# Combine transposes moved to the second slot product, a weight slot loaded in halves, maximum and exponentials in parts, eight output buffers

## The chip, the core and the metric

The kernel runs on one core of a Trainium2 chip. The metric is the device time of one execution in microseconds; the median of three runs counts. TensorE multiplies matrices from SBUF into eight PSUM banks, VectorE (DVE), ScalarE (ACT) and GpSimd (POOL) work elementwise, and SyncE (SP) issues transfers between HBM and SBUF. The engines run on their own and wait for each other only through semaphores.

## The reference

Three stages follow each other, all in float32.

1. Attention over 4 batches and 8 heads, 576 positions of width 64, causal in a window of 128, with a bias that grows with the distance. Its output is x, 2304 rows (tokens) of 512.
2. A mixture of four experts: `out += p[:, e] * (relu(x @ w1[e]) @ w2[e])`, hidden width 1024.
3. A slot mixture, which is the stage that the change touches:

```python
logits = x @ phi                            # 2304 x 32 slots
d = exp(logits - logits.max(0)); d /= d.sum(0) + 1e-9     # over the tokens
slot_input = d.T @ x                        # 8 experts x 4 slots x 512
slot_out[e] = relu(slot_input[e] @ w1[e]) @ w2[e]         # 512 -> 1024 -> 512
c = exp(logits - logits.max(1)); c /= c.sum(1) + 1e-9     # over the slots
return c @ slot_out
```

## The kernel before

Each engine has its own program, written out in order, and the programs meet in semaphores. Attention and the four experts run in three passes over the tokens (attention of the next pass lies among the expert products of this one). The accumulator `acc` holds all 2304 tokens as NT = 18 tiles of 128 tokens by 512. When the last expert is done the tail begins, the stage of the third step of the reference.

**Logits.** TensorE transposes the 18 tiles of `acc` (x_transposes). ScalarE copies the even tiles and VectorE the odd ones from PSUM to three `xTl` buffers of two tiles. TensorE multiplies each pair with `phi` (logits_t), ScalarE copies the result of up to four tiles to `lt_sb` (lgT_copy), TensorE transposes it back (logits, L1521), and VectorE reduces it to `lg` (group_logits, L1195). The groups are LOG_G = 4, 4, 4, 4, 2 tiles.

**Dispatch weights.** VectorE takes the maximum of `lg` over all tiles (L1210, `tmax`), TensorE transposes it (L1545), VectorE finishes it (L1212) and spreads it on a diagonal (L1214), TensorE broadcasts it (L1549). VectorE subtracts (L1216, `dsh`), ScalarE takes the exponential (L991), TensorE multiplies `dsh` with `acc`, 18 tiles (L1554), and VectorE sums `dsh` (L1224). `keep_warm(n)` (L1292) is n transposes whose result nobody reads. In the same time the combine weights are made from `lg`: maximum, subtraction, exponential (L993), sum, reciprocal, product. They are split into a high and a low part in `c_parts` (s_chi, s_clo).

**Slot experts.** Their weights, 32 MB, come as 16 groups of 2 MB: groups 0 to 7 for the first product, 8 to 15 for the second. Eleven slots in SBUF hold them in the order of `SLOTS`; the groups from 11 on reuse the first slots as the first product leaves them (semaphore s_e1). Many slots lie over tensors that are dead by then: `slot_logit` (group 9) over the xTl and lt_sb buffers, `slot_acc` (group 10) over the first eight tiles of `acc`, and `h2`, `slot_hi` and `slot_out` lie over `slot_x`. The first three groups are loaded by GpSimd during the last pass, all others by SP in order, each behind one wait: slot_logit waits for the last logits (s_lg), slot_acc for the eighth tile of L1554 (s_acc_free). Group 15 comes in two halves (L605, L606).

The first product (L1572) multiplies groups 0 to 7 into two banks. After each of the groups 1 to 5 TensorE transposes one group of combine weights (combine_transposes, L1529, 18 transposes in all), and ScalarE copies them to `cT` (L975). ScalarE then applies relu (`h2`, L1005), TensorE transposes h2 (L1588), VectorE copies it to `h2T` (L1268), which GpSimd has cleared (L782). `h2T` lies over the first part of `c_parts`, so that the clearing waits for the last combine transposes (s_ct). The second product (L1599) multiplies groups 8 to 15, and `slot_hi` and `slot_out` hold its result.

**Output.** For each tile TensorE multiplies `cT` with `slot_out` (L1612) into one of four banks; ScalarE copies the even tiles (L1014) and VectorE the odd ones (L1282) to `o_sb`, four buffers of two tiles in `slot_w2`; SP stores each pair (L611, 512 KB). The fifth pair and later ones wait until the store that used their buffer has landed (s_out).

Of the kernel before, what the change touches and what calls it, by code (L numbers as in the profile page):

```python
# [16 lines left out]
def build(nc, q_t, k_t, v_n, probs, w1, w2, phi, m2w1, m2w2, out):  # L17
# [68 lines left out]
    LOG_G = [4, 4, 4, 4, 2]  # L86
    assert sum(LOG_G) == NT

    ctx = ExitStack()
    with ctx:  # L90
# [29 lines left out]
        with region():  # L120
            c_parts = sb("c_parts", [P, NT, P], F32R)
        h2T = sb("h2T", [P, 2, 8, P])
        sb("acc_pad", [P, NT * (D - P) - D - 2 * 8 * P - 4096])
# [65 lines left out]
        sb("after_w1", [P, 4 * 1024 - F - 2 * D])  # L189
        slot_h = sb("slot_h", [P, 4, 1024])  # L190
        with region():

            xTl = [sb(f"xTl{i}", [P, KD, 2 * P]) for i in range(3)]
            lt_sb = [sb(f"lt_sb{i}", [P, 512]) for i in range(2)]
# [9 lines left out]
        dsh = sb("dsh", [P, NT, NS])  # L204
        sTp = sb("sTp", [P, KD, E2, NS])
# [10 lines left out]
        o_sb = [slot_w2[:, i, :].rearrange("p (t d) -> p t d", t=2) for i in range(4)]  # L216
# [50 lines left out]
        s_gm = sem("s_gm")  # L267
        s_lg = sem("s_lg")
# [32 lines left out]
        s_out = [sem(f"s_out{i}") for i in range(4)]  # L301
# [159 lines left out]
        SLOTS = slot_early + [slot_w0, slot_w1, slot_xT, slot_x, slot_w2, slot_h, slot_logit, slot_acc]  # L461
# [36 lines left out]
        def _(sp):  # L498
# [88 lines left out]
            for n in range(EARLY, len(GROUPS)):  # L587
                slot = group_slot(n)
                if n >= len(SLOTS):
                    sp.wait_ge(s_e1, n - len(SLOTS) + 1)  # L590
                elif slot is slot_w0:
                    sp.wait_ge(s_mm1, FROM + NPROD * (ALL_UNITS - 1))
                elif slot is slot_w1:
                    sp.wait_ge(s_mm1, FROM + NPROD * ALL_UNITS)
                elif slot is slot_w2:
                    sp.wait_ge(s_mm2, FROM + NTP * ALL_UNITS)
                elif slot is slot_logit:
                    sp.wait_ge(s_lg, 5)
                elif slot is slot_acc:
                    sp.wait_ge(s_acc_free, 1)  # L600
                if n < 15:
                    sp.dma_start(*group_load(n)).then_inc(s_ws[n], 16)
                else:
                    dst, src = group_load(n)
                    sp.dma_start(dst[:, :, 0:D], src[:, :, 0:D]).then_inc(s_ws[n], 16)  # L605
                    sp.dma_start(dst[:, :, D:F], src[:, :, D:F]).then_inc(s_last, 16)  # L606
            for g in range(NT // 2):
# [4 lines left out]
                             o_sb[g % 4]).then_inc(s_out[g % 4], 16)  # L612
            for i in range(4):
                sp.wait_ge(s_out[i], 16 * len(range(i, NT // 2, 4)))
# [3 lines left out]
        def _(pool):  # L618
# [160 lines left out]
            pool.memset(ones[:, :], 1.0).then_inc(s_cz, 1)  # L779
            pool.memset(sTp[:, :, :, :], 0.0).then_inc(s_cz, 1)  # L780
            pool.wait_ge(s_ct, 5)
# [4 lines left out]
        def _(act):  # L786
# [192 lines left out]
            for t in range(0, NT, 2):  # L979
                act.wait_ge(s_xt, t + 1)  # L980
                if t >= 6:
                    act.wait_ge(s_lt, t // 2 - 2)
                act.activation(xTl[t // 2 % 3][:, :, 0:P],
# [6 lines left out]
            act.wait_ge(s_dd, 1)  # L990
            act.activation(dsh[:, :, :], dsh[:, :, :], ACT.Exp).then_inc(s_de, 1)  # L991
# [9 lines left out]
            for g in range(5):  # L1001
                cT_copy(g)
            for c in range(2):
                act.wait_ge(s_hid, c + 1)
                act.activation(h2[:, c * 512:(c + 1) * 512], ps_e1[c][:, :], ACT.Relu).then_inc(s_h2, 1)  # L1005
            act.wait_ge(s_part, 3)
# [3 lines left out]
            for t in range(0, NT, 2):  # L1010
                act.wait_ge(s_y, t + 1)
                if t >= 8:
                    act.wait_ge(s_out[t // 2 % 4], 16 * (t // 8))
                act.activation(o_sb[t // 2 % 4][:, 0, :], ps_out[t % 4][:, :], ACT.Copy).then_inc(s_ya, 1)  # L1014
# [3 lines left out]
        def _(dve):  # L1018
# [180 lines left out]
            for t in range(1, NT, 2):  # L1199
                dve.wait_ge(s_xt, t + 1)  # L1200
                if t >= 6:
                    dve.wait_ge(s_lt, t // 2 - 2)
                dve.tensor_copy(xTl[t // 2 % 3][:, :, P:2 * P],
                                ps_x[t % 2][:, :].rearrange("p (k c) -> p k c", k=KD)).then_inc(s_xtd, 1)
                if t % 4 == 1 and t >= 9:
                    group_logits(t // 4 - 2)
            group_logits(3)
            group_logits(4)
            dve.wait_ge(s_lgc, 5)
            dve.reduce_max(tmax[:, :], lg[:, :, :].rearrange("p t s -> p s t"), axis=AX.X).then_inc(s_gm, 1)  # L1210
# [5 lines left out]
            dve.tensor_tensor(dsh[:, :, :], lg[:, :, :],  # L1216
                              ps_gb[:, 0:NS].unsqueeze(1).broadcast_to([P, NT, NS]),
                              ALU.subtract).then_inc(s_dd, 1)
# [4 lines left out]
            dve.wait_ge(s_de, 1)  # L1223
# [54 lines left out]
            for t in range(1, NT, 2):  # L1278
                dve.wait_ge(s_y, t + 1)
                if t >= 8:  # L1280
                    dve.wait_ge(s_out[t // 2 % 4], 16 * (t // 8))
                dve.tensor_copy(o_sb[t // 2 % 4][:, 1, :], ps_out[t % 4][:, :]).then_inc(s_yd, 1)  # L1282
# [3 lines left out]
        def _(pe):  # L1286
# [215 lines left out]
            def logits_t(m):  # L1502
# [6 lines left out]
                for k in range(KD):  # L1509
                    ins = pe.matmul(ps_lt[g % 2][k * NS:(k + 1) * NS, c0:c0 + 2 * P], phi_sb[:, k, :],  # L1510
                                    xTl[m % 3][:, k, :], start=True, stop=True, skip_group_check=True)
# [39 lines left out]
            pe.wait_ge(s_de, 1)  # L1551
            for t in range(NT):
                g = t % 4
# [13 lines left out]
            for n in range(8):  # L1567
# [11 lines left out]
                if n == 1:  # L1579
                    pe.wait_ge(s_chi, 2)  # L1580
                    pe.wait_ge(s_clo, 1)
                if 1 <= n < 6:
                    combine_transposes(n - 1)
# [8 lines left out]
            for n in range(8, 16):  # L1592
                _, r, k = GROUPS[n]
                pe.wait_ge(s_ws[n], 16)
# [44 lines left out]
```

## Time and profile before

| | us |
|---|---|
| median of three runs | 985.5 |
| lowest, highest | 984.19, 986.63 |
| the profiled execution, its time | 986.28 |
| its span, first to last instruction | 984.4 |
| of it the tail, from the first tile transposes at 903.36 | 81.0 |

The profile is of one execution, which took 986.28 us; every duration below comes from it. Times in the rows are microseconds from the start of the span unless they are marked ns. PE is TensorE, PEclk its granted clock as a share of full speed. A DMA share is the mean busy share of the core's 16 DMA engines, and "landing" is the time from the issue of a transfer to its end. In the chain each piece is the work that the next one waited for.

### The profile page before, as it was taken

What the parts mean: (1) busy time and instruction counts of PE and PEld (TensorE: products, weight loads), DVE (VectorE), ACT (ScalarE), POOL (GpSimd) and SP (SyncE); (2) the same over time, 40 slices, a digit from 0 to 9 for tenths busy, and PEclk for the clock granted to TensorE, in tenths of its full rate; (3) what the DMA queues carried; (4) which work ended last, traced back from release to release, by engine and by line L of the source; (5) the groups of instructions that cost most, each with busy time, mean ns of one, the idle gap of its engine ahead of it and who ended that gap; (6) DMA issues with size and microseconds to landing.
All of it is one profiled execution on the core that took longest, in us unless ns stands there. A gap on an engine that the chain in (4) does not pass through costs nothing.

```text
span 984.4 us, 18544 instructions
## 1 busy us (share of the span) xinstructions
PE 953.0 (97%) x6077; PEld 790.7 (80%) x6077; DVE 567.0 (58%) x1097; ACT 463.9 (47%) x1022; POOL 637.9 (65%) x570
## 2 busy tenths in 40 slices
PE   8899999999999999999999999999999999999896
PEld 5578888888888888888888888878889989897532
DVE  4645565565565685665565565755665656555602
ACT  5776544544544664444454454554344444332312
POOL 4786667567669797666666677896867666651000
PEclk9899999999999999999999999999999999999998
DMA  8634314213213223223223221127212222137896
GB/s 255 189 94 133 90 44 131 89 54 121 89 64 112 90 65 112 91 68 107 89 78 97 89 86 44 47 87 298 86 43 85 65 63 85 44 125 284 339 381 239
DMA packets 86404, 116.92 MB, mean 119 GB/s; under 512 B 6208, under 2 KB 56896, under 8 KB 86352
## 3 DMA queue, kind: packets, MB, share of 16 engines
q1 hardware_dynamic: 84736, 109.89, 34.3%
q0 software_dynamic: 1616, 6.36, 1.6%
q8 instruction: 30, 0.49, 0.2%
q14 instruction: 22, 0.18, 0.1%
HBM read 111.51 MB, written 4.72 MB: 118 GB/s over the span
## 4 chain that ended last, share of the span: by engine, by line
PE 82%; POOL 4%; issue 3%; DVE 3%; ACT 3%; DMA 1%; DVEq 0%; POOLq 0%; ACTq 0%; SPq 0%
PE banks L1435 37%; PE banks L1416 31%; PE banks L1359 3%; PE banks L1311 2%; PE banks L1572 1%; PE banks L1599 1%; POOL h_lo L688 1%; PE banks L1333 1%; DVE w_lo L1098 1%; PE banks L1380 1%; ACT pr L796 1%; PE banks L1335 1%; POOL ws_lo L679 1%; DMA out<-slot_w 1%; PE banks L1498 1%
## 5 line engine op out<-in xcount | busy, mean ns | idle before, releaser
L1126 DVE SCALAR_TENSOR_TENSOR acc<-banks,prob,acc 128x512 f32<-128x512 f32 x288 | 215.4, 748 | 194.0 <-PE banks L1435 193.8
L1435 PE MATMUL banks<-w_hi,h_lo 128*128 128x512 f32 x576 | 228.8, 397 | 0.0
L1435 PE MATMUL banks<-w_hi,h_hi 128*128 128x512 f32 x576 | 226.5, 393 | 1.8 <-POOL h_lo L688 1.8
L1435 PE MATMUL banks<-w_lo,h_hi 128*128 128x512 f32 x576 | 227.9, 396 | 0.0
L688 POOL TENSOR_TENSOR h_lo<-c,h_hi 128x384 fp32r<-128x384 f32 x141 | 147.5, 1062 | 104.9 <-ACT c L883 104.8
L881 ACT ACTIVATE h_hi<-c 128x384 fp32r<-128x384 f32 x141 | 73.1, 518 | 152.3 <-PE banks L1435 95.8
L679 POOL TENSOR_TENSOR ws_lo<-w_sum,ws_hi 128x1024 fp32r<-128x1024 f32 x47 | 115.5, 2457 | 42.0 <-ACT ws_hi L857 41.9
L1416 PE MATMUL banks<-xT_hi,ws_hi 128*128 128x384 f32 x376 | 128.5, 342 | 1.5 <-POOL ws_lo L679 1.5
L1435 PEld LDWEIGHTS banks<-w_hi,h_lo 128*128 128x128 f32 x576 | 108.3, 188 | 23.1
L1416 PE MATMUL banks<-xT_lo,ws_hi 128*128 128x384 f32 x376 | 126.5, 336 | 0.0
L1416 PE MATMUL banks<-xT_hi,ws_lo 128*128 128x384 f32 x376 | 126.1, 335 | 0.0
L1435 PEld LDWEIGHTS banks<-w_hi,h_hi 128*128 128x128 f32 x576 | 108.4, 188 | 20.6 <-issue 5.7
L652 POOL TENSOR_TENSOR pr<-pr,rinv 128x384 f32<-128x384 f32 (+1 forms) x72 | 57.5, 802 | 99.4 <-DVE rinv L1066 99.3
L1435 PEld LDWEIGHTS banks<-w_lo,h_hi 128*128 128x128 f32 x576 | 108.2, 188 | 13.6
L679 POOL TENSOR_TENSOR w_lo<-w_raw,w_hi 128x1024 fp32r<-128x1024 f32 x48 | 115.5, 2406 | 3.0
L796 ACT ACTIVATE pr<-neg_s,negmax 128x192 f32<-128x192 f32 (+1 forms) x144 | 62.4, 436 | 80.7 <-DVE negmax L1056 80.6
L1416 PE MATMUL banks<-xT_hi,w_hi 128*128 128x384 f32 x282 | 99.4, 352 | 0.6 <-ACT u L867 0.6
L881 ACT ACTIVATE h_hi<-banks 128x384 fp32r<-128x384 f32 x47 | 23.1, 491 | 157.4 <-PE banks L1435 157.4
L1416 PE MATMUL banks<-xT_lo,w_hi 128*128 128x384 f32 x282 | 95.3, 338 | 0.0
L1416 PE MATMUL banks<-xT_hi,w_lo 128*128 128x384 f32 x282 | 94.9, 336 | 0.0
L1113 DVE TENSOR_TENSOR u<-banks,u 128x384 f32<-128x384 f32 x94 | 52.4, 557 | 67.6 <-PE banks L1416 36.5
L1113 DVE TENSOR_TENSOR c<-banks,u 128x384 f32<-128x384 f32 x141 | 77.5, 550 | 22.8 <-PE banks L1416 22.5
(176 smaller groups left out, 1601.8 us busy)
## 6 DMA issues: line engine op xcount, KB each, us to landing
w_raw<-w SPq DMA_DIRECT2D x96, 512.0 KB, 4.1
slot_w<-m2w SPq DMA_DIRECT2D x4, 2048.0 KB, 11.7
v_b<-v_n SPq DMA_DIRECT2D x24, 256.0 KB, 5.3
slot_early<-m2w POOLq DMA_DIRECT2D x3, 2048.0 KB, 13.4
slot_early<-m2w SPq DMA_DIRECT2D x3, 2048.0 KB, 11.4
v_a<-v_n SPq DMA_DIRECT2D x20, 256.0 KB, 5.4
out<-slot_w SPq DMA_DIRECT2D x9, 512.0 KB, 4.5
q_b<-q_t SPq DMA_DIRECT2D x12, 288.0 KB, 4.7
```

The source lines that it names most:

```text
L652: pool.tensor_tensor(buf[:, :, 0:w], buf[:, :, 0:w], rinv[:, a, :].unsqueeze(2).broadcast_to([P, 2, w]), ALU.mult).then_inc(s_norm, 1)
L679: pool.tensor_tensor(lo[i][:, :, :] if part == 0 else lo[i][:, :, :, :], raw[i][:, :, :] if part == 0 else raw[i][:, :, :, :], (hi[i][:, : ...
L688: pool.tensor_tensor(h_tile(h_lo, f, b), c[:, :], h_tile(h_hi, f, b).bitcast(F32), ALU.subtract).then_inc(s_lop, 1)
L796: ins = act.activation(buf[:, h, 0:w], neg_s[a % 2][:, h, 0:w], ACT.Exp, bias=negmax[:, a, h:h + 1], scale=-1.0, accum_out=rsum[:, a, h:h ...
L881: ins = act.activation(dst, c, ACT.Relu)
L1098: dve.tensor_tensor(w2_lo[i][:, :, :], w2_raw[i][:, :, :], w2_hi[i][:, :, :].bitcast(F32), ALU.subtract).then_inc(s_w2lo, 1)
L1113: dve.tensor_tensor(dst[:, :], ps_p[n][:, 0:TB], x[:, :], ALU.add).then_inc(s_u, 1)
L1126: dve.scalar_tensor_tensor(acc[:, tile, :], ps_y[tt % 2][:, :], prob[:, tile, bass.ds(e, 1)], acc[:, tile, :], ALU.mult, ALU.add).then_inc ...
L1311: ins = pe.matmul(ps_s[QS * j:QS * j + QS, h, :], q_sb[b][h * DH:(h + 1) * DH, QS * t:QS * t + QS], k_sb[b][h * DH:(h + 1) * DH, QS * (t - ...
L1359: ins = pe.matmul(ps_o[h * DH:(h + 1) * DH, c0:c0 + QS], v_sb[buf_of(p, n, w)][:, t - 2 + 2 * m, h * DH:(h + 1) * DH], rhs[:, h, m, QS * j ...
L1416: ins = pe.matmul(ps_p[n][:, 0:TB], w, x[:, kk, n, :], start=kk == 0 and m == 0 and n not in (2, 3, 6), stop=kk == 1 and m == 2, skip_grou ...
L1435: ins = pe.matmul(ps_y[tt % 2][:, :], hh[:, f, tt * P:(tt + 1) * P], wp[u % 2][:, f, :], start=m == 0, stop=m == 3 * FT - 1)
```

## The change

Seven edits, all in the tail:

- The combine transposes leave the first slot product and stand before groups 9 to 13 of the second. ScalarE's cT copies come after its two h2 copies.
- `h2T` moves from the memory of `c_parts` into `slot_x`. GpSimd clears it when the first product has read slot_x, which is now group 5; slot_x and slot_xT change places in `SLOTS`.
- There are two xTl buffers instead of three, and they lie in the second half of slot_logit. The lt_sb buffers move over sTp, so GpSimd clears sTp only when the last logits are transposed. The first half of slot_logit is loaded without a wait, the second when the last pair of tiles has been multiplied with phi.
- The maximum over the tiles is taken over tiles 0 to 11 before the last two groups are reduced, over tiles 12 to 17 behind them, and a third instruction combines the two.
- VectorE's subtraction and ScalarE's exponential of `dsh` are done for tiles 0 to 7 and then for 8 to 17; TensorE's product waits for the first part at tile 0 and for the second at tile 8.
- VectorE's sum of dsh waits for both parts.
- Eight output buffers instead of four, the other four in slot_xT. SP waits for eight semaphores at the end.

The diff, cut where it repeats these things:

```diff
@@ -84,6 +84,9 @@
+    FIRST_LOG = 12
+    DHALF = [slice(0, 8), slice(8, NT)]
@@ -117,10 +120,7 @@
-with region():
-    c_parts = sb("c_parts", [P, NT, P], F32R)
-h2T = sb("h2T", [P, 2, 8, P])
-sb("acc_pad", [P, NT * (D - P) - D - 2 * 8 * P - 4096])
+c_parts = sb("c_parts", [P, NT, P], F32R)
@@ -186,12 +186,13 @@
-sb("after_w1", [P, 4 * 1024 - F - 2 * D])
+h2T = sb("h2T", [P, 2, 8, P])
...
-    xTl = [sb(f"xTl{i}", [P, KD, 2 * P]) for i in range(3)]
-    lt_sb = [sb(f"lt_sb{i}", [P, 512]) for i in range(2)]
+    sb("logit_head", [P, 2, 1024])
+    xTl = [sb(f"xTl{i}", [P, KD, 2 * P]) for i in range(2)]
@@ -202,6 +203,8 @@
+with region():
+    lt_sb = [sb(f"lt_sb{i}", [P, 512]) for i in range(2)]
@@ -213,7 +216,8 @@
-o_sb = [slot_w2[:, i, :].rearrange("p (t d) -> p t d", t=2) for i in range(4)]
+o_sb = [slot[:, i, :].rearrange("p (t d) -> p t d", t=2) for slot in (slot_w2, slot_xT) for i in range(4)]
+NO = len(o_sb)
@@ -458,7 +463,7 @@
-SLOTS = slot_early + [slot_w0, slot_w1, slot_xT, slot_x, slot_w2, slot_h, slot_logit, slot_acc]
+SLOTS = slot_early + [slot_w0, slot_w1, slot_x, slot_xT, slot_w2, slot_h, slot_logit, slot_acc]
@@ -594,11 +599,14 @@
             sp.wait_ge(s_mm2, FROM + NTP * ALL_UNITS)
-        elif slot is slot_logit:
-            sp.wait_ge(s_lg, 5)
         elif slot is slot_acc:
             sp.wait_ge(s_acc_free, 1)
-        if n < 15:
+        if slot is slot_logit:
+            dst, src = group_load(n)
+            sp.dma_start(dst[:, 0:2, :], src[:, 0:2, :]).then_inc(s_ws[n], 16)
+            sp.wait_ge(s_lt, NT // 2)
+            sp.dma_start(dst[:, 2:4, :], src[:, 2:4, :]).then_inc(s_ws[n], 16)
+        elif n < 15:
             sp.dma_start(*group_load(n)).then_inc(s_ws[n], 16)
@@ -609,9 +617,9 @@
-                     o_sb[g % 4]).then_inc(s_out[g % 4], 16)
-    for i in range(4):
-        sp.wait_ge(s_out[i], 16 * len(range(i, NT // 2, 4)))
+                     o_sb[g % NO]).then_inc(s_out[g % NO], 16)
+    for i in range(NO):
+        sp.wait_ge(s_out[i], 16 * len(range(i, NT // 2, NO)))
@@ -777,8 +785,10 @@
+    pool.wait_ge(s_lg, len(LOG_G))
     pool.memset(sTp[:, :, :, :], 0.0).then_inc(s_cz, 1)
-    pool.wait_ge(s_ct, 5)
+    pool.wait_ge(s_e1, 1 + SLOTS.index(slot_x))
     pool.memset(h2T[:, :, :, :], 0.0).then_inc(s_cz, 1)
@@ -978,17 +988,18 @@
-        if t >= 6:
-            act.wait_ge(s_lt, t // 2 - 2)
-        act.activation(xTl[t // 2 % 3][:, :, 0:P],
+        if t >= 4:
+            act.wait_ge(s_lt, t // 2 - 1)
+        act.activation(xTl[t // 2 % 2][:, :, 0:P],
...
-    act.wait_ge(s_dd, 1)
-    act.activation(dsh[:, :, :], dsh[:, :, :], ACT.Exp).then_inc(s_de, 1)
+    for i in range(2):
+        act.wait_ge(s_dd, i + 1)
+        act.activation(dsh[:, DHALF[i], :], dsh[:, DHALF[i], :], ACT.Exp).then_inc(s_de, 1)
@@ -998,20 +1009,20 @@
-    for g in range(5):
-        cT_copy(g)
...
+    for g in range(5):
+        cT_copy(g)
...
-        if t >= 8:
-            act.wait_ge(s_out[t // 2 % 4], 16 * (t // 8))
-        act.activation(o_sb[t // 2 % 4][:, 0, :], ps_out[t % 4][:, :], ACT.Copy).then_inc(s_ya, 1)
+        if t >= 2 * NO:
+            act.wait_ge(s_out[t // 2 % NO], 16 * (t // (2 * NO)))
+        act.activation(o_sb[t // 2 % NO][:, 0, :], ps_out[t % 4][:, :], ACT.Copy).then_inc(s_ya, 1)
@@ -1198,29 +1209,35 @@
         dve.wait_ge(s_xt, t + 1)
-        if t >= 6:
-            dve.wait_ge(s_lt, t // 2 - 2)
-        dve.tensor_copy(xTl[t // 2 % 3][:, :, P:2 * P],
+        if t >= 4:
+            dve.wait_ge(s_lt, t // 2 - 1)
+        dve.tensor_copy(xTl[t // 2 % 2][:, :, P:2 * P],
                         ps_x[t % 2][:, :].rearrange("p (k c) -> p k c", k=KD)).then_inc(s_xtd, 1)
...
+    dve.wait_ge(s_lgc, 3)
+    dve.reduce_max(rds[:, :], lg[:, 0:FIRST_LOG, :].rearrange("p t s -> p s t"), axis=AX.X).then_inc(s_tm, 1)
     group_logits(3)
...
     dve.wait_ge(s_lgc, 5)
-    dve.reduce_max(tmax[:, :], lg[:, :, :].rearrange("p t s -> p s t"), axis=AX.X).then_inc(s_gm, 1)
+    dve.reduce_max(rdi[:, :], lg[:, FIRST_LOG:NT, :].rearrange("p t s -> p s t"), axis=AX.X).then_inc(s_tm, 1)
+    dve.wait_ge(s_tm, 2)
+    dve.tensor_tensor(tmax[:, :], rds[:, :], rdi[:, :], ALU.max).then_inc(s_gm, 1)
     dve.wait_ge(s_gt, 1)
...
     dve.wait_ge(s_gb, 1)
-    dve.tensor_tensor(dsh[:, :, :], lg[:, :, :],
-                      ps_gb[:, 0:NS].unsqueeze(1).broadcast_to([P, NT, NS]),
-                      ALU.subtract).then_inc(s_dd, 1)
+    for part in DHALF:
+        dve.tensor_tensor(dsh[:, part, :], lg[:, part, :],
+                          ps_gb[:, 0:NS].unsqueeze(1).broadcast_to([P, part.stop - part.start, NS]),
+                          ALU.subtract).then_inc(s_dd, 1)
     dve.reduce_max(cmx[:, :], lg[:, :, :], axis=AX.X).then_inc(s_cs, 1)
...
                       ALU.subtract).then_inc(s_cs, 1)
-    dve.wait_ge(s_de, 1)
+    dve.wait_ge(s_de, 2)
     dve.reduce_sum(dsum[:, :], dsh[:, :, :].rearrange("p t s -> p s t"), axis=AX.X).then_inc(s_ds, 1)
@@ -1277,9 +1294,9 @@
-        if t >= 8:
-            dve.wait_ge(s_out[t // 2 % 4], 16 * (t // 8))
-        dve.tensor_copy(o_sb[t // 2 % 4][:, 1, :], ps_out[t % 4][:, :]).then_inc(s_yd, 1)
+        if t >= 2 * NO:
+            dve.wait_ge(s_out[t // 2 % NO], 16 * (t // (2 * NO)))
+        dve.tensor_copy(o_sb[t // 2 % NO][:, 1, :], ps_out[t % 4][:, :]).then_inc(s_yd, 1)
@@ -1508,7 +1525,7 @@
-                            xTl[m % 3][:, k, :], start=True, stop=True, skip_group_check=True)
+                            xTl[m % 2][:, k, :], start=True, stop=True, skip_group_check=True)
@@ -1548,8 +1565,9 @@
     keep_warm(8)
-    pe.wait_ge(s_de, 1)
     for t in range(NT):
+        if t == 0 or t == DHALF[1].start:
+            pe.wait_ge(s_de, 1 if t == 0 else 2)
         g = t % 4
@@ -1576,11 +1594,6 @@
             ins.then_inc(s_e1, 1)
-        if n == 1:
-            pe.wait_ge(s_chi, 2)
-            pe.wait_ge(s_clo, 1)
-        if 1 <= n < 6:
-            combine_transposes(n - 1)
     for c in range(2):
@@ -1591,7 +1604,12 @@
         _, r, k = GROUPS[n]
-        pe.wait_ge(s_ws[n], 16)
+        pe.wait_ge(s_ws[n], 32 if group_slot(n) is slot_logit else 16)
+        if n == 9:
+            pe.wait_ge(s_chi, 2)
+            pe.wait_ge(s_clo, 1)
+        if 9 <= n < 14:
+            combine_transposes(n - 9)
         for f in range(2):
```

## Rows read from the trace of the kernel before

**Rows 1.** The page: chain by engine, and a group (line, tiles, count | busy us, mean ns).

```profile
PE 82%; POOL 4%; issue 3%; DVE 3%; ACT 3%; DMA 1%; DVEq 0%; POOLq 0%; ACTq 0%; SPq 0%
...
L1126 DVE SCALAR_TENSOR_TENSOR acc<-banks,prob,acc 128x512 f32<-128x512 f32 x288 | 215.4, 748 | 194.0 <-PE banks L1435 193.8
```

**Rows 2.** The chain that ended last, 850 to 990, in order: start us, us, what.

```profile
921.11 1.03 DVE lg L1195 x2
...
922.16 1.12 DVE tmax L1210
...
924.70 0.77 DVE dsh L1216
...
925.48 0.69 ACT dsh L991
...
926.22 4.51 PE banks L1554 x36
...
933.24 3.64 PE banks L1572 x32
936.88 0.59 PE banks L1529 x4
...
950.58 0.69 PE banks L1588 x4
...
951.36 0.76 DVE h2T L1268 x3
...
952.89 13.98 PE banks L1599 x128
```

**Rows 3.** SP's queue from 878 on: start us, us (all rows merged), what it issues.

```profile
921.45 0.37 SPq L602 DMA_DIRECT2D slot_logit<-m2w  x1
...
935.23 4.53 SPq L602 DMA_DIRECT2D slot_early<-m2w  x3
...
944.68 4.91 SPq L606 DMA_DIRECT2D slot_w<-m2w  x1
970.09 9.79 SPq L611 DMA_DIRECT2D out<-slot_w  x9
```

**Rows 4.** DMA issues at 921 and at 946 to 949: KB each, us to landing.

```profile
slot_logit<-m2w SPq DMA_DIRECT2D x1, 2048.0 KB, 7.7
...
slot_w<-m2w SPq DMA_DIRECT2D x1, 1024.0 KB, 20.0
```

**Rows 5.** Stretches of the tail: us, length, PEclk, DMA share, GB/s.

```profile
920.70:922.60 1.90, 1.00 0.15 50
...
936.80:962.60 25.80, 1.00 1.02 401
...
956.00:962.00 6.00, 1.00 1.04 390
...
971.00:983.00 12.00, 0.68 1.03 378
```

**Rows 6.** VectorE's instructions by shape, from 903 to 985.

```profile
L1195 DVE TENSOR_REDUCE lg<-banks 128x64 f32<-128x256 f32 x1 | 0.4, 415 | 0.0
...
L1235 DVE TENSOR_SCALAR rds<-banks 128x32 f32<-128x32 f32 x1 | 0.2, 190 | 1.1 <-PE banks L1560 1.1
```

**Rows 7.** Timelines of VectorE, GpSimd and TensorE: start us, us, instruction, count, idle before.

```profile
898.12 0.75 DVE L1126 SCALAR_TENSOR_TENSOR acc<-banks,prob,acc 128x512 f32<-128x512 f32 x1 [0.63 <-PE banks L1435]
...
898.25 0.95 POOL L780 MEMSET sTp<- 128x1024 f32 x1
...
919.66 0.68 DVE L1195 TENSOR_REDUCE lg<-banks 128x128 f32<-128x512 f32 x1
...
924.59 1.09 PE L1292 MATMUL banks<-ident 128*128 128x128 f32 x8
...
926.82 1.17 DVE L1224 TENSOR_REDUCE dsum<-dsh 128x32 f32<-128x576 f32 x1
...
947.07 1.80 POOL L782 MEMSET h2T<- 128x2048 f32 x1 [47.87 <-PE banks L1529]
```

More of the change, by code:

```diff
@@ L267, in build @@
         s_gm = sem("s_gm")
+        s_tm = sem("s_tm")
         s_lg = sem("s_lg")
@@ L300, in build @@
         s_yd = sem("s_yd")
-        s_out = [sem(f"s_out{i}") for i in range(4)]
+        s_out = [sem(f"s_out{i}") for i in range(NO)]
         FROM = 10
```

## The prediction

> **What bounds the kernel now.** I read the page's chain first [rows 1]. TensorE carries 82% of the chain that ended last. Its granted clock is full in the stretches of the tail up to 962.6 [rows 5]. The change touches nothing ahead of the last 80 us: the tensors that the expert loops use keep their places in SBUF, since every region that is re-cut keeps its size (3 x 1024 + 2 x 512 columns for xTl and lt_sb before, 2048 + 2 x 1024 for logit_head and xTl after; h2T's 2048 columns take the place of after_w1's 2048). So the whole question is the tail, and there I followed the chain in order of time [rows 2]. It is one thread. TensorE makes the logits until 921.1; VectorE reduces them, then takes the maximum (922.16, 1.12 us); after a broadcast VectorE subtracts (924.70), ScalarE takes the exponential (925.48) and TensorE resumes at 926.22. The first slot product runs from 933.24, with the combine transposes (L1529) cut into it, to 950.58; the second from 952.89 for 13.98 us without a pause; then the output leaves from 970.09.
>
> Then I asked which transfers stand behind this thread: when SP issues them [rows 3], when they land [rows 4], and how full the DMA engines are [rows 5]. The engines are full from 936.8 to 962.6 (share 1.02), the weight loads, and again from 971 to 983 (1.03, at 378 GB/s), the output. So in this tail only two kinds of time can be won: the thread from 903 to 970, and the output, which is a transfer.
>
> **Maximum in parts.** VectorE's reduction of logits costs 415 ns for 256 elements [rows 6] and 0.68 us for 512 [rows 7]: 1.04 ns an element over about 0.15 us fixed. The maximum strides over the tiles in SBUF: 1.12 us for 576, with the same 0.15 fixed that is 1.68 ns an element. Twelve tiles (384) then cost 0.79 us, six (192) 0.47. The first part can start when group 2 is reduced (919.66 + 0.68 = 920.34), and with 0.03 of hand-over ends at 921.17; the next reduction started at 921.11, so it comes 0.06 late. Behind it: 922.19, 0.03 for the hand-over, 0.47, 0.03, and a 128x32 combination, which I price by the 190 ns of L1235, also 128x32 [rows 6]: end at 922.91 against 923.28. Gain 0.35 us; 0.15 if six tiles take 0.65, 0.5 if both parts scale with their size.
>
> **Subtraction and exponential in halves.** Halves are 256 and 320 of 576 elements. The subtraction takes 0.77 us [rows 2]; at VectorE's 1.04 ns an element the first half takes 0.77 - 320 x 1.04 ns = 0.43. ScalarE's exponential of 576 takes 0.69 [rows 2]; for 256 it is 0.31 if all of it scales and 0.39 with 0.15 fixed, and I take 0.42. The first half is ready 0.43 + 0.02 + 0.42 + 0.04 = 0.91 us after the subtraction begins; now it is 926.22 - 924.70 = 1.52. Gain 0.61. There is a floor: eight keep_warm transposes start at 924.59 [rows 7] and take about 0.13 us each, so TensorE is free at about 925.61, which is also a gain of 0.61. I take 0.6 (bounds 0.3 and 0.65). The second half (0.50 and 0.48 us) is ready about 0.5 us after the first, while TensorE works on the first eight tiles for 8/18 of 4.51 = 2.0 us. VectorE pays 0.07 for the extra instruction: the dsum reduction [rows 7] would end at 927.7 on the shifted clock, where TensorE wants it at about 929.7. If that cover were gone the 0.07 would count.
>
> One rule stands against both cuts. The Trainium skill, "VectorE: DVE Perf Modes", section on the TRN2 errata, says that SBUF operands pay a fixed latency for each instruction and advises tiles of at least 512 elements. By the advice alone three more instructions at about 0.15 us would be a loss of some 0.45 us. The trace has the same fixed part [rows 6, 7], but puts the added instructions behind work that runs meanwhile, so only the 0.06 and the combination reach the path.
>
> **Combine transposes moved.** The first product takes 950.58 - 933.24 = 17.34 us with them, the second, as many matmuls without them, 13.98 [rows 2]. So 3.36 us leave the first and, with the same 18 transposes between the same shapes, 3.36 enter the second: net 0. The transposes alone are at most 5 x 0.59 = 2.95, so I keep 0.4 us either way as the bound. The waits on s_chi and s_clo are old by then. On ScalarE the five cT copies now queue behind the two h copies, and the last stands two groups before the end of the second product; slot_hi behind it isn't touched.
>
> **h2T.** Its clearing takes 1.80 us on GpSimd [rows 7]. It now waits for group 5 of the first product, which leaves groups 6 and 7 (2 x 1.72 us) and the h copy before VectorE's first h2T copy. VectorE's copy now begins at 951.36, so then at 951.36 - 3.36 - 0.95 = 947.05; group 5 ends at 932.29 + 6 x 1.72 = 942.6, so the clearing is over at about 944.7. Covered by 2.3 us; beyond that each us counts fully. The clearing of sTp (0.95 us) moves from 898 to about 921.5, and is wanted at 931.9. An accumulation of VectorE that ran beside it at 898.12 took 0.75 us [rows 7], and the 288 of its line take 748 ns on average [rows 1], so I add nothing for VectorE beside it at the new place.
>
> **Two xTl buffers.** The copy of tile t now waits for s_lt at t//2 - 1. TensorE's order is that product first and the transposes of tile t after it, so the wait is already met: 0.
>
> **The split load.** The first half of slot_logit no longer waits for s_lg and is issued behind slot_h; the second goes at s_lt 9, at 920.5 instead of 921.45 [rows 3]. It fills the hole at 920.7 to 922.6 (share 0.15) [rows 5]. But its group is wanted at 952.89 + 16 records of 0.107 = 954.6, some 4 us earlier after the change, and had landed at 921.45 + 7.7 = 929.2 [rows 4]. It could help only by bringing slot_acc and what follows forward; slot_acc waits for the eighth tile of the dispatch product, and group 11 for the first group of the first product. Both move with the thread. Gain 0.
>
> **Do the loads still keep up?** The last half group was issued at 944.68 and landed 20.0 us later, at 964.7 [rows 3, 4]. TensorE wants it after 120 of 128 records, 952.89 + 120 x 0.107 = 965.8. Slack 1.1 us. After the change the want moves by -0.95 only (3.36 out, 3.36 in) and the chain of loads, released by group 11 at 935.23, by -0.95 too; the later loads are issued up to 3 us earlier but stand in a full queue. No stall, 1.1 us of cover.
>
> **Eight output buffers.** With four, the fifth pair must wait for the first store to land, and the later ones in turn. But the engines are full from 971 on; 4.72 MB at 378 GB/s are 12.5 us, which is the time from 971 to 983.5. More issued stores only wait longer. Gain 0 (bounds -0.2 and +0.7, the latter at the loads' 401 GB/s: 11.8 us). SP ends on eight semaphores instead of four, behind the last landing; by the hand-overs of 0.02 to 0.04 us between the pieces of the chain [rows 2] I take +0.1.
>
> **Sum.** -0.35 - 0.6 + 0.1 = -0.85. The profiled run took 986.28 (span 984.4), so it would be 985.4. That run is 0.8 above the median of 985.5, and from the median it is 984.6.
>
> **Rivals.**
> - *Transposes for nothing* (4%): the second product would be waiting for something, and the moved transposes fill the gaps. All of 3.36 would be won: 984.6 - 3.4 = 981.2. Against it: 13.98 us in one piece [rows 2], 0.107 us a record throughout.
> - *The output was held by its buffers* (6%): stores at the loads' 401 GB/s, 983.9. For: the last pairs do wait for buffers, and the stores are issued over 9.8 us [rows 3]. Against: share 1.03 from 971 to 983 [rows 5].
> - *The parts bring nothing* (8%): the added instructions and a wait inside the dispatch product eat them: 985.5.
> - *The loads end the second product* (6%), the slower side. From 956 to 962, with most loads queued, the engines moved 390 GB/s against 401 over the whole stretch [rows 5]. The five loads from group 11 on are 10.5 MB, 26.2 us at 401. If the deeper queue held all of them at 350 they would take 30.0, 3.8 more; 1.1 is slack, so the end moves by +2.7, less 0.85: 987.3. It decides below about 385 GB/s (1.1 us late), and undoes the gain below 373.
> - The forecast, 984.6, has 76%.
>
> **How the numbers follow.** I take 0.3% (3 us) as about what this kernel's measurement can tell from no change; the three runs of before spread over 2.4. The forecast's own terms give 984.0 to 985.2, the scatter of the runs about 1 us around that. The range 983.1 to 986.3 takes in the output and the no-gain cases; it leaves out most of the first and last rivals and the outer scatter, together less than 2 in 10. Faster by over 0.3% (under 982.5): the first rival and a little scatter, 0.07. Slower (over 988.5): half of the load rival's tail and scatter, 0.05. Within: 0.88.
>
> **What would show it.** After: two reductions in place of L1210 and the transpose of tmax at about 922.95; L1554 starting at 925.3, with no pause at its ninth tile; the first product near 14.0 us, the second near 17.3 with five sets of L1529 inside; no wait on DMA in either; GpSimd's 1.80 us over before VectorE's first h2T copy; no output copy waiting for a store, and yet share 1.0 to the end and about 13.9 us from the first store to the last landing. I am wrong if the second product grows by much less than 3.4 us or stalls on a load, or if the stores run above 385 GB/s.

## The result, and the profile after

The changed kernel takes 984.0 us (median of 20 runs, 982.88 to 986.58) against 985.56 for the kernel before in the same comparison; the ratio is 0.9984, 95% interval 0.9977 to 0.9991. That is 1.6 us less, with an interval of 0.9 to 2.3: within 0.3%, and on the faster side. The profiled run took 984.29 with a span of 982.5, against 986.28 and 984.4.

The chain by engine has kept its first entry [rows 1]; GpSimd's share went from 4 to 8%, which the last section returns to:

```profile
PE 82%; POOL 8%; DVE 4%; issue 3%; ACT 1%; DMA 1%; SPq 0%; DVEq 0%; POOLq 0%; ACTq 0%
```

The chain in order of time (start us, us, what), to be laid beside [rows 2]:

```profile
919.49 0.83 DVE rds L1220
920.32 0.94 DVE lg L1206 x2
...
921.28 0.49 DVE rdi L1224
...
921.79 0.20 DVE tmax L1226
...
923.36 1.02 PE banks L1309 x8
924.39 4.45 PE banks L1572 x36
...
931.35 13.94 PE banks L1590 x128
...
947.60 1.92 PE banks L1617 x16
949.53 0.59 PE banks L1546 x4
...
965.07 0.70 ACT slot_hi L1020
```

Two exchanges show here. One reduction of 1.12 us has become 0.83 + 0.49 + 0.20 us, of which only the last two stand behind the logits. The chain now puts keep_warm (L1309) in front of the dispatch product (L1572), where it had ScalarE; the two are close, and the part on the subtraction below settles which of them ended the wait. The first slot product is one piece of 13.94 us; the second (L1617) has the combine transposes in it.

Both profiles have the same anchor, TensorE's first tile transpose of the tail, at 903.36 before and at 902.48 after. From there on every distance can be compared, free of what went on before. The profile gives the end of the span to 0.1 us, so a distance to it is good to 0.05 us, the others to 0.01:

| us from the first tile transpose to | before | after |
|---|---|---|
| transpose of the maximum | 19.98 | 19.56 |
| dispatch product | 22.86 | 21.85 |
| first slot product | 29.88 | 28.87 |
| second slot product | 49.53 | 45.12 |
| slot_hi | 63.60 | 62.59 |
| first store issued | 66.73 | 65.71 |
| end of the span | 81.04 | 80.02 |

The tail is 1.02 us shorter: 0.42 by the maximum, 0.59 by subtraction and exponential, nothing that can be told from 0 by everything behind. The other 0.88 us between the two spans lies ahead of the tail, in code that the change doesn't touch. There TensorE had half its clock for different lengths. Stretches of the kernel before (us, length, PE busy, PEclk, DMA share, GB/s) and of the changed one:

```profile
40.00:50.00 10.00, 8.46 (x106) 0.66 0.45 141
...
600.00:700.00 100.00, 97.13 (x505) 0.98 0.37 127
```

```profile
40.00:50.00 10.00, 8.92 (x118) 0.83 0.46 137
...
600.00:700.00 100.00, 96.24 (x508) 1.00 0.37 127
```

The clock alone doesn't account for the 0.88. TensorE was 0.53 us earlier already at 32 us, where the granted clock had been 1.00 in both, and gained 0.35 between 600 and 700. And no_parts (below) has nearly the clock of the kernel before in the two stretches, 0.68 and 0.98, but its anchor at 902.59. In the ten profiles of the experiments below and the two above, the same anchor lies anywhere from 901.66 to 903.70.

VectorE's new instructions by shape (count | busy us, mean ns), which answer to [rows 6]:

```profile
L1220 DVE TENSOR_REDUCE rds<-lg 128x32 f32<-128x384 f32 x1 | 0.8, 827 | 0.0
...
L1233 DVE TENSOR_TENSOR dsh<-lg,banks 128x320 f32<-128x320 f32 x1 | 0.5, 481 | 0.0
L1224 DVE TENSOR_REDUCE rdi<-lg 128x32 f32<-128x192 f32 x1 | 0.5, 479 | 0.0
L1233 DVE TENSOR_TENSOR dsh<-lg,banks 128x256 f32<-128x256 f32 x1 | 0.4, 422 | 0.5 <-PE banks L1566 0.5
...
L1226 DVE TENSOR_TENSOR tmax<-rds,rdi 128x32 f32<-128x32 f32 x1 | 0.2, 193 | 0.0
```

SP's queue (start us, us, what), and behind it the landing of the last half group, which answer to [rows 3, 4]:

```profile
919.65 0.37 SPq L608 DMA_DIRECT2D slot_logit<-m2w  x1
...
933.33 3.80 SPq L610 DMA_DIRECT2D slot_early<-m2w  x3
...
943.28 4.87 SPq L614 DMA_DIRECT2D slot_w<-m2w  x1
968.19 3.10 SPq L619 DMA_DIRECT2D out<-slot_w  x4
971.39 5.16 SPq L619 DMA_DIRECT2D out<-slot_xT  x4
976.64 1.22 SPq L619 DMA_DIRECT2D out<-slot_w  x1
```

```profile
slot_w<-m2w SPq DMA_DIRECT2D x1, 1024.0 KB, 19.4
```

The half group issued at 943.28 landed at 962.7. TensorE wanted it 8 of 128 records (0.86 us) before the end of the second product at 964.99, at 964.1: 1.4 us of cover. The stores are issued over 9.7 us, 9.8 before: SP issues the first four in 3.1 us, and then one each 1.3 to 1.4 us, about as fast as the engines move them (512 KB at 378 GB/s are 1.39 us). Buffers no longer hold them. SP now spends 1.2 us on each of these issues itself.

The stretches of the output (us, length, PEclk, DMA share, GB/s), beside [rows 5]:

```profile
967.00:968.00 1.00, 1.00 0.06 16
968.00:969.00 1.00, 1.00 0.00 0
969.00:970.00 1.00, 1.00 0.92 334
...
972.00:981.00 9.00, 0.78 1.03 378
```

### The profile page after: what moved, and what is told of

It reads as the page before. It is cut to its first block, busy times and chain, and to the rows that moved or that the text cites. A ratio compares the mean times of both kernels' runs of the same rounds, so it can differ in the third digit from the quotient of the medians.

```text
span 982.5 us, 18547 instructions
## 1 busy us (share of the span) xinstructions
PE 950.7 (97%) x6077; PEld 789.1 (80%) x6077; DVE 569.1 (58%) x1100; ACT 464.7 (47%) x1023; POOL 639.3 (65%) x570
## 4 chain that ended last, share of the span: by engine, by line
PE 82%; POOL 8%; DVE 4%; issue 3%; ACT 1%; DMA 1%; SPq 0%; DVEq 0%; POOLq 0%; ACTq 0%
PE banks L1452 36%; PE banks L1433 31%; PE banks L1376 3%; PE banks L1328 2%; POOL h_lo L696 2%; PE banks L1617 1%; PE banks L1590 1%; PE banks L1350 1%; PE banks L1309 1%; DVE w_lo L1109 1%; POOL ws_lo L687 1%; POOL w_lo L687 1%; POOL xt L705 1%; PE banks L1397 1%; PE banks L1352 1%
```

## The experiments

All distances are from the first tile transpose of the same profile. "Tail" is the distance to the end of the span, 81.04 before and 80.02 in the changed kernel. Each kernel has one profile; half_stores8, half_stores4 and whole_logit were executed only once, the others 10 to 12 times.

**parts_only.** The kernel before with the maximum, the subtraction and the exponential in parts, nothing else. Its core, with the waits on s_tm, s_dd and s_de as in the change:

```diff
-            dve.reduce_max(tmax[:, :], lg[:, :, :].rearrange("p t s -> p s t"), axis=AX.X).then_inc(s_gm, 1)
+            dve.reduce_max(rdi[:, :], lg[:, FIRST_LOG:NT, :].rearrange("p t s -> p s t"), axis=AX.X).then_inc(s_tm, 1)
...
+            for part in DHALF:
...
-            pe.wait_ge(s_de, 1)
+                if t == 0 or t == DHALF[1].start:
+                    pe.wait_ge(s_de, 1 if t == 0 else 2)
```

> The kernel before with one part of the change alone: the maximum over tiles 0 to 11 and 12 to 17, and the subtraction and exponential in halves. Everything else as before. Theory A (the whole gain is here): the distance from the first tile transposes of the tail to the dispatch product shrinks from 22.86 us to 21.86, everything behind it keeps its distances, and the tail from the first tile transposes to the end of the span is 80.0 us instead of 81.0; ratio to before near 0.9990. Theory B (half or more of the 1.6 us between the medians comes from the other edits: the loads, the transposes or the buffers): the tail is at most 0.5 us shorter, or the median gains clearly less than that of the change.

Measured: dispatch product at 21.85, first store at 65.72, tail 80.00 us; median 984.76 against 985.28, ratio 0.9998 (0.9987 to 1.0009). The profile gives theory A. The medians don't decide: they gain 0.5 us where the change gained 1.6, which would speak for theory B, but the interval of the ratio, 1.3 us faster to 0.9 slower, can't tell 0 from 1 us.

**no_parts.** The complement: the changed kernel with these in one piece again:

```diff
-            for part in DHALF:
...
-                if t == 0 or t == DHALF[1].start:
-                    pe.wait_ge(s_de, 1 if t == 0 else 2)
+            pe.wait_ge(s_de, 1)
```

> The changed kernel with the maximum, the subtraction and the exponential in one piece again, so that the moved transposes, h2T's place, the split load, two xTl buffers and eight output buffers stand alone. Theory A: nothing is gained: the second slot product starts 3.4 us earlier and takes 3.4 us longer, the first store leaves 66.7 us after the first tile transposes as in the kernel before, the tail is 81.0 us, ratio 1.000 (0.9995 to 1.0005). Theory B: the tail is 80.5 us or less and the ratio 0.9994 or less.

Measured: dispatch product at 22.86, first store at 66.73, tail 81.01, ratio 1.0003 (0.9994 to 1.0012). Its chain has the two products that it was to have:

```profile
932.47 13.94 PE banks L1583 x128
...
948.72 1.92 PE banks L1610 x16
```

The second product starts 3.4 us earlier and the first store leaves at the same distance. Theory B is out: the other four of the seven edits (transposes, h2T, xTl with the split load, output buffers) together bring nothing that can be told from 0 (81.01 against 81.04).

**four_buffers.**

```diff
-        NO = len(o_sb)
+        o_sb = o_sb[:4]
+        NO = len(o_sb)
```

> The changed kernel with four output buffers. Theory A (the output is set by its transfers): the copies of pairs 5 to 9 wait for landings again, the DMA engines are full all the same, and the time from the first store's issue to the end of the span stays 14.3 us within 0.2. Theory B (the buffers bring time): it grows by 0.5 us or more.

Measured: first store to end 14.27 us against 14.31, tail 79.98, ratio 0.9996 (0.9986 to 1.0005). ScalarE waits for landings again (start us, us, instruction, idle before), and a stretch of the output shows the engines full all the same:

```profile
971.25 0.60 ACT L1026 ACTIVATE slot_w<-banks 128x512 f32<-128x512 f32 x1 [1.77 <-DMA out<-slot_w]
...
976.79 0.60 ACT L1026 ACTIVATE slot_w<-banks 128x512 f32<-128x512 f32 x1 [0.98 <-DMA out<-slot_w]
```

```profile
970.00:980.00 10.00, 0.67 1.03 378
```

**transposes_back.** The changed kernel with combine_transposes behind groups 1 to 5 of the first product and the cT copies ahead of the h2 copies.

```diff
+                if 1 <= n < 6:
+                    combine_transposes(n - 1)
...
-                if 9 <= n < 14:
-                    combine_transposes(n - 9)
```

> The changed kernel with the combine transposes back in the first slot product, after its groups 1 to 5, and everything else of the change kept. Theory A (they cost the same in both places): the first product grows from 13.94 us to 17.3 us, the second shrinks from 17.4 to 14.0, the last load still lands about 1 us before it is wanted, and the time to the first store doesn't move (0.2 us). Theory B (in the second product they fill gaps, or their early place delays the loads): the first store comes 0.5 us later or more.

Measured: tail 80.02, ratio 0.9991 (0.9982 to 1.0000). From its chain:

```profile
931.14 3.64 PE banks L1590 x32
934.78 0.59 PE banks L1546 x4
...
950.80 13.98 PE banks L1617 x128
```

From start to the transposes of h2 the first product takes 17.27 us against 13.87; to slot_hi the second takes 14.07 against 17.47. 3.40 us in either place. The last half group is there 1.3 us before it is wanted. Theory A.

**half_stores8, half_stores4.** The changed kernel with half of each store left out, with eight and with four buffers.

```diff
-                sp.dma_start(out[2 * g * P:(2 * g + 2) * P, :].rearrange("(t p) d -> p t d", p=P),
-                             o_sb[g % NO]).then_inc(s_out[g % NO], 16)
+                sp.dma_start(out[2 * g * P:(2 * g + 2) * P, 0:D // 2].rearrange("(t p) d -> p t d", p=P),
+                             o_sb[g % NO][:, :, 0:D // 2]).then_inc(s_out[g % NO], 16)
```

> The changed kernel storing only the left half of the columns of each pair: half of the output is left out. If the transfers set the end, as I hold, the output stage loses the transfers' time until the copies bind: the last copy ends 6.5 us after the first one begins, and one short store follows, so that the time from the first store's issue to the end is about 8 us instead of 14.3. If SP's issue or the landing of each store set it, it would stay above 12 us.

> The same with four output buffers: half of the output is left out. With transfers of half the length the buffers come free sooner than the next four pairs are copied or about then. If buffers can matter at all it is here, where the transfers no longer fill the engines: I expect 0.3 to 1.5 us more than with eight buffers. If it is the same, four buffers are enough at this copy rate in any case.

Measured: first store to end 8.77 us with eight buffers and 8.81 with four, against 14.31. Half of the bytes gone take 5.5 us with them, so the transfers set the end. I had expected 8 us and the copies as the new bound. They are not: the last store is issued at 973.46, 2.8 us before the data end, and the engines stay full, at 340 GB/s instead of 378, now in rows of 1 KB instead of 2. So four buffers are enough even here; my 0.3 to 1.5 us for the missing four was wrong.

```profile
970.00:975.00 5.00, 1.00 1.03 340
```

**whole_logit.**

```diff
-                    sp.dma_start(dst[:, 0:2, :], src[:, 0:2, :]).then_inc(s_ws[n], 16)
                     sp.wait_ge(s_lt, NT // 2)
-                    sp.dma_start(dst[:, 2:4, :], src[:, 2:4, :]).then_inc(s_ws[n], 16)
+                    sp.dma_start(dst, src).then_inc(s_ws[n], 16)
```

> The changed kernel with slot_logit loaded in one piece when the last pair of tiles is multiplied with phi. Theory A (the load isn't on the path): the DMA engines rest for 1.5 to 2 us at 921 again, groups 9 and 10 land later, the first store moves by less than 0.1 us. Theory B (the early half frees the queue for slot_acc and the reused slots): the last half group lands 1 us later or more and the second product waits for it.

Measured: first store at 65.71, tail 79.98. The hole is back, but about 1 us wide (its row below, share 0.37) instead of the 1.5 to 2 expected; the last half group comes with 1.0 us of cover instead of 1.4. The split buys cover that nothing uses. Theory A.

```profile
919.00:920.00 1.00, 1.00 0.37 98
```

**smaller_parts.** A step beyond the change, from what the sum says of keep_warm's floor.

```diff
-    DHALF = [slice(0, 8), slice(8, NT)]
+    DHALF = [slice(0, 4), slice(4, NT)]
...
-        lg = sb("lg", [P, NT, NS])
+        lg_all = sb("lg", [P, NT + 1, NS])
+        lg = lg_all[:, 0:NT, :]
...
-            dve.reduce_max(rds[:, :], lg[:, 0:FIRST_LOG, :].rearrange("p t s -> p s t"), axis=AX.X).then_inc(s_tm, 1)
+            dve.reduce_max(lg_all[:, NT, :], lg[:, 0:FIRST_LOG, :].rearrange("p t s -> p s t"), axis=AX.X).then_inc(s_tm, 1)
...
-            dve.reduce_max(rdi[:, :], lg[:, FIRST_LOG:NT, :].rearrange("p t s -> p s t"), axis=AX.X).then_inc(s_tm, 1)
-            dve.wait_ge(s_tm, 2)
-            dve.tensor_tensor(tmax[:, :], rds[:, :], rdi[:, :], ALU.max).then_inc(s_gm, 1)
+            dve.wait_ge(s_tm, 1)
+            dve.reduce_max(tmax[:, :], lg_all[:, FIRST_LOG:NT + 1, :].rearrange("p t s -> p s t"), axis=AX.X).then_inc(s_gm, 1)
...
-            keep_warm(8)
+            keep_warm(4)
```

> A step beyond the change: tiles 0 to 3 and 4 to 17 as the two parts of subtraction and exponential, four keep_warm transposes instead of eight in front of the dispatch product, and the partial maximum stored as a nineteenth tile of logits, so that the last reduction takes it in and no combination is needed. By the terms of the sum the dispatch product starts 0.37 us earlier after the broadcast (the subtraction of 128 elements 0.28, the exponential 0.28, hand-overs 0.06 against 0.99 now), the maximum ends 0.15 earlier, tail 79.5 us. If the second part (ready 1.4 us after the subtraction begins) is late, the product stalls at its fifth tile; if four transposes are too few for the clock, the granted clock drops.

Measured: the first store comes 65.30 us after the anchor, 0.41 earlier than in the changed kernel, the granted clock holds and the dispatch product has no stall. 0.17 of it is the maximum (0.15 expected) and 0.25 the subtraction and exponential (0.37 expected). But the tail is 80.95 us, 0.93 longer, with a ratio of 0.9997 (0.9988 to 1.0006). From its chain:

```profile
920.75 0.55 DVE tmax L1226
...
922.70 0.30 DVE dsh L1233
...
923.02 0.32 ACT dsh L1003
...
967.25 5.05 DMA out<-slot_w
```

The first store lands 5.05 us after its issue, where it took 3.2 us in the kernel before (issue at 970.09 [rows 3], landing at 973.28) and 3.0 in the changed one. The output takes 15.65 us instead of 14.31. The expectation had nothing of this. In the packet records of the trace one thing differs: 16 KB of instructions come over the same DMA engines near the start of the output. In all nine other profiles up to then that fetch starts 0.38 to 0.56 us before the first store is issued and is over when its data begin. Here it starts 1.09 us behind the issue, among the stores, and takes 1.85 us; in the others it took 0.94 to 1.44.

**fewer_warm.** This takes the fetch by itself: the changed kernel with four transposes less at a place where TensorE idles.

```diff
             logits(4)
-            keep_warm(8)
+            keep_warm(4)
```

> The changed kernel with four keep_warm transposes instead of eight behind the last logits, where TensorE is idle for 0.64 us anyway before it transposes the maximum. The work on the path is that of the changed kernel; only TensorE's program is shorter by four transposes ahead of the output. Theory C (the last 16 KB of instructions is fetched when TensorE's program comes to a fixed place, and falls among the stores when that place comes later): the fetch that started 0.39 us before the first store's issue in the changed kernel starts 0.5 to 1.5 us behind it, takes over 1.5 us instead of 0.95, the first store takes 5 us to land instead of 3.1, and the output stage takes 15.5 us instead of 14.3. Theory D (what slowed the stores of the run with smaller parts is the earlier output itself, or chance): fetch and output stage are those of the changed kernel, 14.3 us.

**smaller_shifted.** The kernel of smaller_parts with four transposes more at that place, so that the program is as long as in the changed kernel.

```diff
             logits(4)
-            keep_warm(8)
+            keep_warm(12)
```

> The kernel with smaller parts, but with twelve keep_warm transposes behind the last logits, so that TensorE's program is as long as in the changed kernel. Theory C: the fetch is back in front of the first store's data, the output stage takes 14.3 us again, and the tail is 79.6 us, 0.4 less than in the changed kernel; ratio to the kernel before 0.9980 or a little less. If twelve transposes outlast the maximum, up to 0.1 us of that is lost. Theory D: the output stage stays at 15.6 us.

Measured for fewer_warm: every distance up to the first store is that of the changed kernel (65.72), and the fetch starts 1.12 us behind the issue and takes 1.75. The output takes 15.52 us, the tail 81.24; the median is 985.74 against 985.84, ratio 0.9993 (0.9978 to 1.0008). The chain, and the stretches of the output (us, length, PEclk, DMA share, GB/s):

```profile
967.38 4.97 DMA out<-slot_w
```

```profile
967.00:968.00 1.00, 1.00 0.00 0
...
970.00:971.00 1.00, 1.00 1.01 369
971.00:972.00 1.00, 1.00 0.62 234
972.00:980.00 8.00, 0.70 1.03 379
```

There is no fetch at 967 to 968, where the changed kernel has its 16 GB/s; and from 971 to 972 the engines are busy only 0.62 of the time. SP issued the fifth store 4.2 us after the first, where it is 3.2 in the changed kernel. The landing events of the trace, sixteen for each store, show how the time goes. In the changed kernel the fifteenth and the sixteenth piece of the first store land at 971.20 and 971.23. In fewer_warm fifteen have landed by 970.39 and the last lands at 972.35; it is 2.1 us behind the others in the second store and still 0.8 in the ninth (smaller_parts has the same pattern). So one piece in sixteen falls back by 2 us and the other fifteen don't. That it is the one whose DMA engine also has the fetch is inferred from the time: the trace doesn't name engines. Meanwhile SP stands at the issue of the third store for 2.30 us, where the changed kernel stands for 1.19 at the fourth, and the engines of the fifteen run dry. SP's queue in the changed kernel and then in fewer_warm, both from 970.2 to 970.9:

```profile
970.11 1.19 SPq L619 DMA_DIRECT2D out<-slot_w  x1
```

```profile
968.67 2.30 SPq L619 DMA_DIRECT2D out<-slot_w  x1
```

Counted from the first issue, the fifteen are through with the last store 0.46 us later than in the changed kernel (14.33 against 13.87), and the late one 0.8 behind them: that is the 1.2 us. What SP waits for isn't shown. It isn't the landing of the whole first store, because in fewer_warm SP begins to issue the fifth at 971.60, before the first has landed in full.

Measured for smaller_shifted: the fetch starts 0.53 us before the first store's issue again. The output takes 14.37 us, the tail 79.70; median 984.6 against 985.84, ratio 0.9990 (0.9979 to 1.0000). SP's queue has the pace of the changed kernel again:

```profile
969.03 3.10 SPq L620 DMA_DIRECT2D out<-slot_w  x4
972.22 5.17 SPq L620 DMA_DIRECT2D out<-slot_xT  x4
977.48 1.20 SPq L620 DMA_DIRECT2D out<-slot_w  x1
```

Theory C holds in both directions, and D is out, as far as one profile of each kernel goes: in both with TensorE's program four transposes shorter the fetch falls among the stores, in the other ten it is over when their data begin. smaller_shifted has the shortest tail of all, 0.32 us under the changed kernel. By the runs alone it can't be told from it.

## Why the prediction was right

**What bounds the tail, and the sum.** The step held: one thread and two transfer stretches. The thread lost 1.01 us where the sum had 0.95, and nothing else moved. From the median that gave 984.6, and 984.0 was measured. The range by itself proves little, since no gain at all (985.5) lay in it too; what bears the prediction out is that the terms are found one by one in the profiles. The 0.6 us between forecast and median is not in the tail of any profile. The runs of one comparison spread over 4 us, and ahead of the tail the profiles alone spread over 2, so I don't give it a cause.

**Maximum in parts.** Predicted 0.35, measured 0.42. The parts cost 0.83, 0.48 and 0.19 us against 0.79, 0.47 and 0.19. Most of the missing 0.07 is the 0.06 us of delay that the term had charged to the first part. VectorE begins the next reduction before the running one ends, 17.76 us from the anchor as in the kernel before (17.75), so that the first part delayed nothing:

```profile
919.49 0.83 DVE L1220 TENSOR_REDUCE rds<-lg 128x32 f32<-128x384 f32 x1
920.24 1.01 DVE L1206 TENSOR_REDUCE lg<-banks 128x128 f32<-128x512 f32 x2
```

**Subtraction and exponential.** Predicted 0.6, measured 0.59, with 422 ns and 419 ns for the first half against 0.43 and 0.42. The floor of eight transposes did not end the wait, though the chain names keep_warm: its last transpose has a modelled end of 924.38, behind the product's start. TensorE's weight loader for the product waited for ScalarE (TensorE's weight loads from 923 to 925: start us, us, instruction, idle before):

```profile
924.33 0.16 PEld L1572 LDWEIGHTS banks<-acc,dsh 128*32 128x32 f32 x8 [0.18 <-ACT dsh L1002]
```

The product starts 0.05 us behind the end of the exponential (924.28 to 924.33), as in the kernel before (926.17 to 926.22) and in smaller_parts (923.33 to 923.38). The prediction had priced a transpose at 0.13 us, which made floor and exponential equal. The loads of the eight take 0.86 us, 0.11 each, so the floor lay about 0.1 us lower. smaller_parts took 0.25 us more out of this stretch, which is what its smaller first parts save (0.29 and 0.31 us against 0.42 and 0.42). It also halved the transposes there, and no run has the one without the other.

**The rule on small tiles.** In the changed profile the fixed part is there (827 ns for 384 elements and 479 for 192 leave 0.13 us), VectorE has three instructions more, and yet the path is shorter: 1.01 us were won. By the advice of the Trainium skill ("VectorE: DVE Perf Modes", section on the TRN2 errata) alone it would have been 0.45 lost. The measurement decides: the advice counts the cost of one instruction, and not what runs beside it.

**Combine transposes.** Net 0 by prediction; 3.40 us left the first product and 3.40 entered the second, and taking the move back alone changed nothing. The rival that they cost nothing there is dead.

**h2T and sTp.** GpSimd clears h2T in the place foreseen (start us, us, instruction, idle before), 2.3 us before VectorE's first h2T copy at 946.07:

```profile
941.95 1.81 POOL L792 MEMSET h2T<- 128x2048 f32 x1 [20.40 <-PE banks L1590]
```

The clearing of sTp runs at 920.59 beside VectorE's last two reductions of logits, which take 1.01 us there against 1.02 before.

**Loads.** Predicted 1.1 us of cover, measured 1.4, and 1.0 in whole_logit. Most of the difference is the price of a record: 0.107 us in the prediction, where 13.98 us for 128 are 0.109, which gives the kernel before 1.3. The rival that the loads end the second product is refuted for this kernel. Beyond what point it would bite wasn't tried.

**Output buffers and end.** Predicted 0, with +0.1 for the four further semaphores. The output takes 14.31 us with four as with eight; the +0.1 isn't seen, within the 0.05 us to which the end is known. half_stores8 shows why: bytes set it.

What the prediction didn't have at all is the place of the instruction fetch near the output. That the term was safely left out was luck. It didn't matter, because the change leaves TensorE's program as long ahead of the output as it was. Had it been four transposes shorter, the whole gain would have gone, as in fewer_warm (tail 81.24).

## What to carry to other kernels

Cut an operation on the path into parts only where the second part lies beside other work, and compute the floor under the first: here eight idle-time transposes ended within about 0.1 us of what they covered. Where two limits lie that close, look at what the waiting instruction waited for, and not only at the chain. Before you add buffers or bring loads forward, look at the busy share of the DMA engines in that stretch: a wait for a buffer costs nothing while they are full. For a gain of a thousandth anchor two profiles at the same instruction and compare distances; the medians of ten runs couldn't tell it.

## What the hardware showed unexpectedly

- **An instruction fetch among stores costs more than itself.** 16 KB take 0.94 to 1.44 us ahead of the stores and 1.75 to 1.85 us among them, and the output grew by 1.2 and 1.3 us (fewer_warm, smaller_parts). Where the fetch falls depends on how many instructions TensorE's program has ahead of it.
- **Stores with rows of 2 KB ran at 378 to 380 GB/s, with rows of 1 KB at 340,** both at a busy share of 1.03.
- **SP gets only three to four stores of 512 KB ahead, even with free buffers.** In the changed kernel it stood at the issue of the fourth for 1.19 us, until 971.30, just behind the landing of the first (971.23). In fewer_warm it stood 2.30 us at the third and then issued the fourth and began the fifth before the first had landed (972.35).
- **The throttle in the head differs from run to run.** The clock fell to half for 3.4 or 6.8 us near 40 us in all twelve profiles, and in five once more later. GpSimd's 8% in the chain after the change belongs to that untouched part; I didn't look for its cause.
